# Start of a fused attention and expert kernel: decay tables from an integer power, gap rows by DMA, other order of the first two attention units, last scatter waits on SyncE

## What was changed

`powr`'s first column is made by one instruction on the bits of w as an integer (subtract a constant, multiply by -64) in place of the reciprocal, the six squarings and a copy. `w`, `u` and the first four `tt` come with zero (for w: filled) gap rows from DRAM, so the memsets of the gaps and SyncE's waits on them go. The order on PE, DVE and POOL ahead of and in the first unit is another, and so are the numbers of matmuls without use (`fill`) between them. SyncE, not GpSimd, waits for the last scatters.

```diff
+CLEAR_MADE = 13
-N_TABLE_RS = 15
-N_TABLE_KPOW = 18
-N_TABLE = 20
+N_TABLE_RS = 9
+N_TABLE_KPOW = 12
+N_TABLE = 14
+ONE_BITS = 0x3f800000
-KICK = 4
+KICKS = [24, 8, 6]
...
         @block.sync
-            def load_tt(b, n):
+            def load_tt(b, n, high=D):
                 for a in range(2):
-                    sp.dma_start(tt[b][a * HALF:a * HALF + D, :, :, :],
-                                 tt_d[bass.ds(n, 1), a * D:(a + 1) * D, :, :, :].rearrange("o p a q t -> p (o a) q t")).then_inc(tt_in[b], 16)
+                    rows = slice(a * HALF, min(a * HALF + high, HD))
+                    sp.dma_start(tt[b][rows, :, :, :],
+                                 tt_d[bass.ds(n, 1), rows, :, :, :].rearrange("o p a q t -> p (o a) q t")).then_inc(tt_in[b], 16)
...
-            sp.wait_ge(w_gap, 1)
-            for a in range(2):
-                sp.dma_start(w_s[a * HALF:a * HALF + D, :], w_d[a * D:(a + 1) * D, :]).then_inc(w_s_in, 16)
+            sp.dma_start(w_s[:, :], w_d).then_inc(w_s_in, 16)
             for b in range(B):
-                sp.wait_ge(tt_gap[b], 1)
-                load_tt(b, b)
+
+                load_tt(b, b, HALF)
                 load_nn(b, b)
                 if b == 0:
-                    sp.wait_ge(u_gap, 1)
-                    for a in range(2):
-                        sp.dma_start(u_pair[a * HALF:a * HALF + D, :, :], u_d[a * D:(a + 1) * D, :, :]).then_inc(const_in, 16)
+                    sp.dma_start(u_pair[:, :, :], u_d).then_inc(const_in, 16)
...
+            for t in range(TT):
+                sp.wait_ge(scattered[t], 16 * E)
         @block.gpsimd
-            for b in range(2, B):
-                pool.memset(tt[b][0:HALF, :, :, :], 0.0).then_inc(tt_gap[b], 1)
+            pool.memset(ones[:, :], 1.0).then_inc(made, 1)
...
-            pool.wait_ge(scaled, 1)
+            pool.wait_ge(table, N_TABLE_KPOW)
             bonus(0, 0)
-            bonus(0, 1)
             pool.wait_ge(table, N_TABLE)
             updates(0, 0)
+            bonus(0, 1)
             units(0, False)
...
-            for t in range(TT):
-                pool.wait_ge(scattered[t], 16 * E)
         @block.vector
-            dve.memset(w_s[:, :], 1.0).then_inc(w_gap, 1)
-            dve.memset(u_pair[:, :, :], 0.0).then_inc(u_gap, 1)
-            for b in range(2):
-                dve.memset(tt[b][32:HALF, :, :, :], 0.0).then_inc(tt_gap[b], 1)
+            tab(dve.memset(zeros[:, :], 0.0))
             dve.memset(u_ps[:, 0:PAIRS * D], 0.0)
...
-            dve.wait_ge(w_s_in, 32)
-            tab(dve.reciprocal(w_inv[:, 0, :], w_s[:, :]))
-            for k in range(6):
-                tabbed()
-                tab(dve.tensor_tensor(w_inv[:, k + 1, :], w_inv[:, k, :], w_inv[:, k, :], ALU.mult))
+            dve.wait_ge(w_s_in, 16)
+            tab(dve.tensor_scalar(powr[:, :, 0:1].bitcast(i32), w_s[:, :].unsqueeze(2).bitcast(i32),
+                                  float(ONE_BITS + ONE_BITS // HALF), -float(HALF), ALU.subtract, ALU.mult))
             tabbed()
-            tab(dve.tensor_copy(powr[:, :, 0:1], w_inv[:, 6, :].unsqueeze(2)))
-            tabbed()
-            dve.wait_ge(made, 3)
...
             def key_rows_turned():
-                dve.wait_ge(kt_ready, 1)
+                dve.wait_ge(own_ready, 1)
...
                         mask(*one)
+                    if is_first(i) and b == 0:
+                        state_sum(0, 0)
                     if not last or b < B - 2:
                         scale(*two)
...
             scale(0, 0)
             key_rows()
-            dve.wait_ge(made, 13)
+            dve.wait_ge(made, 5)
             mask(0, 0)
+            dve.wait_ge(kt_ready, 1)
+            scale(0, 1)
             key_rows_turned()
-            scale(0, 1)
-            state_sum(0, 0)
             units(0, False)
...
         @block.tensor
-            def front(i, b):
+            def scores(i, b):
-                if is_first(i) and b == 1:
-                    fill(KICK, j)
...
+            def inter(i, b):
...
                     if not end:
-                        front(i + (b + 1) // B, (b + 1) % B)
-                    if not is_first(n):
+                        scores(i + (b + 1) // B, (b + 1) % B)
+                        inter(i + (b + 1) // B, (b + 1) % B)
+                    if is_first(n):
+                        state_update(0, 0)
+                    else:
                         turn(n - 1, (b - 1) % B)
                     back(i, b)
...
-            pe.wait_ge(made, 6)
-            fill(30, 1)
-            front(0, 0)
-            fill(KICK, 1)
-            pe.wait_ge(made, 13)
+            pe.wait_ge(made, 1)
+            fill(KICKS[0], 1)
+            pe.wait_ge(table, N_TABLE_RS)
+            fill(KICKS[1], 1)
+            scores(0, 0)
+            pe.wait_ge(made, 4)
             turn_keys()
-            pe.wait_ge(table, N_TABLE)
-            pe.wait_ge(const_in, 48)
+            inter(0, 0)
+            pe.wait_ge(const_in, 32)
             pe.wait_ge(nn_in[0], 16)
             own_term(0, 0)
-            state_update(0, 0)
+            fill(KICKS[2], 1)
             units(0, False)
```

More of the change, by code:

```diff
@@ L52 @@
 SCALES = sorted(step for step in RAMP_AT if step > 1)
-SEARCH_MADE = 14 + 2 * len(SCALES)
+CLEAR_MADE = 13
+SEARCH_MADE = CLEAR_MADE + 2 * len(SCALES)
 FAR = 9999.0
 CLOSED = 1.0e38
-N_TABLE_RS = 15
-N_TABLE_KPOW = 18
-N_TABLE = 20
+N_TABLE_RS = 9
+N_TABLE_KPOW = 12
+N_TABLE = 14
+ONE_BITS = 0x3f800000
 EARLY = NU - B
@@ L166, in build @@
         w_s = sb("w_s", [HD, PAIRS], f32, att)
-        w_inv = sb("w_inv", [HD, 7, PAIRS], f32, att)
         powr = sb("powr", [HD, PAIRS, P + 1], f32, att)
@@ L233, in build @@
         kt_ready = sem("kt_ready")
-        w_gap, u_gap, tt_gap = sem("w_gap"), sem("u_gap"), [sem(f"tt_gap{b}") for b in range(B)]
         w_s_in = sem("w_s_in")
@@ L365, in _ @@
                 load_expert(i + 1)
+            for t in range(TT):
+                sp.wait_ge(scattered[t], 16 * E)
         @block.gpsimd
         def _(pool):
-            for b in range(2, B):
-                pool.memset(tt[b][0:HALF, :, :, :], 0.0).then_inc(tt_gap[b], 1)
+            pool.memset(ones[:, :], 1.0).then_inc(made, 1)
             pool.memset(ident[:, :], 0.0).then_inc(made, 1)
             pool.memset(causal[:, :], 1.0).then_inc(made, 1)
[L374 to L378, removed]
             for b in range(B):
                 pool.memset(state[b][:, :], 0.0).then_inc(state_ready, 1)
-            pool.wait_ge(made, 7)
+            pool.wait_ge(made, 3)
             pool.affine_select(out=ident[:, :], in_=ident[:, :], compare_op=ALU.not_equal, fill=1.0, base=0,
@@ L386, in _ @@
                                pattern=[[1, P]], channel_multiplier=-1).then_inc(made, 1)
+            pool.memset(before[:, :], 0.0).then_inc(made, 1)
+            pool.memset(ones_but0[:, :], 1.0).then_inc(made, 1)
+            pool.memset(ones48[:, :], 1.0).then_inc(made, 1)
+            pool.wait_ge(made, 8)
             pool.affine_select(out=before[:, :], in_=before[:, :], compare_op=ALU.is_gt, fill=-1.0, base=0,
@@ L406, in _ @@
                 pool.memset(scaled_ones[s][:, :], float(s)).then_inc(made, 1)
-            pool.wait_ge(made, 14 + len(SCALES))
+            pool.wait_ge(made, CLEAR_MADE + len(SCALES))
             for s in SCALES:
@@ L516, in _ @@
             act.sem_inc(out_ready, TT)
-            act.wait_ge(made, 8)
+            act.wait_ge(made, 4)
             act.activation(hot[:, :, :], ident[:, :].unsqueeze(1).broadcast_to([P, NU, P]), ACT.Copy, scale=0.0).then_inc(hot_clear, 1)
@@ L657, in tabbed @@
                 dve.wait_ge(table, ntab[0])
-            dve.memset(w_s[:, :], 1.0).then_inc(w_gap, 1)
-            dve.memset(u_pair[:, :, :], 0.0).then_inc(u_gap, 1)
-            for b in range(2):
-                dve.memset(tt[b][32:HALF, :, :, :], 0.0).then_inc(tt_gap[b], 1)
+            tab(dve.memset(zeros[:, :], 0.0))
             dve.memset(u_ps[:, 0:PAIRS * D], 0.0)
-            dve.wait_ge(w_s_in, 32)
-            tab(dve.reciprocal(w_inv[:, 0, :], w_s[:, :]))
-            for k in range(6):
-                tabbed()
-                tab(dve.tensor_tensor(w_inv[:, k + 1, :], w_inv[:, k, :], w_inv[:, k, :], ALU.mult))
+            for b in range(B):
+                dve.sem_inc(y_stored[b], 16)
+            dve.wait_ge(w_s_in, 16)
+            tab(dve.tensor_scalar(powr[:, :, 0:1].bitcast(i32), w_s[:, :].unsqueeze(2).bitcast(i32),
+                                  float(ONE_BITS + ONE_BITS // HALF), -float(HALF), ALU.subtract, ALU.mult))
             tabbed()
-            tab(dve.tensor_copy(powr[:, :, 0:1], w_inv[:, 6, :].unsqueeze(2)))
-            tabbed()
-            dve.wait_ge(made, 3)
             for p in range(PAIRS):
@@ L747, in units @@
                     if last and b == B - 2:
+                        dve.wait_ge(made, CLEAR_MADE)
                         dve.wait_ge(logit_ready, EARLY)
@@ L1001, in _ @@
             tabbed()
```

(16 more changed lines are left out.)

## The program it belongs to

```python
for t in range(S):
    kt, vt, rt = (k[:, :, t], v[:, :, t], r[:, :, t])
    cur = np.einsum('bhd,bhe->bhde', u[None] * kt, vt)
    y[:, :, t] = np.einsum('bhd,bhde->bhe', rt, state + cur)
    state = w[None, :, :, None] * state + np.einsum('bhd,bhe->bhde', kt, vt)
```

## Baseline

| what | value |
|---|---|
| time before, median of 3 runs | 831.91 us (828.73 to 832.81) |
| profiled execution, time / span | 829.62 us / 827.9 us |
| PE busy over the span | 779.7 us (94%) |
| DVE busy over the span | 531.0 us (64%) |
| first product `kn` (POOL, L419) | starts at 15.15 us, takes 1.37 us |
| PE busy from 20.00 to 25.00 us, 25.00 to 30.00 us | 5.00 us, 5.00 us |
| mean granted PE clock over the span | 0.969 of full speed |

### Profiler output for the unedited kernel

How to read it: one execution, slowest core, us unless ns; L and a number is a source line. 1 busy time by engine, 2 the same in 40 slices (tenths; PEclk the granted TensorE clock), 3 DMA queues, 4 the chain that set the end, 5 groups by cost and what they waited for, 6 DMA issues and landing times.

```text
span 827.9 us, 19301 instructions
## 1 busy us (share of the span) xinstructions
PE 779.7 (94%) x6994; PEld 744.7 (90%) x6994; DVE 531.0 (64%) x1260; ACT 322.1 (39%) x718; POOL 290.9 (35%) x296
## 2 busy tenths in 40 slices
PE   6999995479999999999999999999999999999995
PEld 5989994368999999999999999999999999999995
DVE  7888886677884785479557945794679326821210
ACT  3556655121443145225422542254225424531432
POOL 7666650010363045304520542053216412621332
PEclk8999997589999999999999999999999999999998
DMA  7687754230230022002200310040004002300000
GB/s 198 190 245 221 239 180 183 77 105 1 77 105 30 0 80 101 29 0 102 78 29 0 124 56 29 0 161 20 29 9 172 0 30 77 105 1 29 1 0 29
DMA packets 22132, 65.01 MB, mean 79 GB/s; under 512 B 3664, under 2 KB 6736, under 8 KB 22096
## 3 DMA queue, kind: packets, MB, share of 16 engines
q1 hardware_dynamic: 19024, 55.08, 20.8%
q0 software_dynamic: 3072, 9.44, 3.3%
HBM read 55.07 MB, written 9.44 MB: 78 GB/s over the span
## 4 chain that ended last, share of the span: by engine, by line
PE 86%; DVE 9%; issue 2%; ACT 1%; POOL 1%; DMA 0%; DVEq 0%; ACTq 0%; POOLq 0%; SPq 0%
PE bank L1333 16%; PE bank L1337 15%; PE bank L1334 15%; PE bank L1391 8%; PE bank L1393 8%; PE bank L1392 8%; PE bank L1155 3%; PE bank L1189 3%; PE bank L1164 3%; PE bank L1218 1%; PE bank L1272 1%; PE bank L1205 1%; PE bank L1226 1%; PE bank L1177 1%; DVE hot L858 1%
## 5 line engine op out<-in xcount | busy, mean ns | idle before, releaser
L493 POOL TENSOR_TENSOR h_lo<-sq,h_hi 128x384 fp32r<-128x384 f32 x128 | 152.6, 1195 | 388.3 <-DVE sq L1060 388.1
L1060 DVE SCALAR_TENSOR_TENSOR sq<-bank,relu 128x384 f32<-128x384 f32 x128 | 70.9, 554 | 127.5 <-ACT relu L618 127.5
L618 ACT ACTIVATE relu<-bank 128x384 f32<-128x384 f32 x128 | 63.1, 493 | 197.1 <-PE bank L1337 177.7
L1391 PE MATMUL bank<-m_hi,h_hi 128*128 128x384 f32 x384 | 132.0, 344 | 1.6 <-DVE m_lo L282 1.6
L1333 PE MATMUL bank<-x_hi,m_hi 128*128 128x384 f32 x384 | 130.1, 339 | 0.4
L1393 PE MATMUL bank<-m_hi,h_lo 128*128 128x384 f32 x384 | 129.6, 338 | 0.0
L1337 PE MATMUL bank<-x_hi,m_lo 128*128 128x384 f32 x384 | 129.5, 337 | 0.0
L1392 PE MATMUL bank<-m_lo,h_hi 128*128 128x384 f32 x384 | 129.4, 337 | 0.0
L1334 PE MATMUL bank<-x_lo,m_hi 128*128 128x384 f32 x384 | 129.1, 336 | 0.0
L612 ACT ACTIVATE h_hi<-bank 128x384 fp32r<-128x384 f32 x64 | 31.5, 492 | 182.1 <-PE bank L1337 182.1
L1052 DVE SCALAR_TENSOR_TENSOR h_lo<-bank,h_hi 128x384 fp32r<-128x384 f32 x64 | 35.5, 555 | 74.2 <-ACT h_hi L612 74.2
(11 more groups left out here) (188 smaller groups left out, 1487.4 us busy)
## 6 DMA issues: line engine op xcount, KB each, us to landing
w_raw<-we_in SPq DMA_DIRECT2D x48, 512.0 KB, 5.0
tt<-tt_in SPq DMA_DIRECT2D x48, 192.0 KB, 4.3
nn<-nn_in SPq DMA_DIRECT2D x24, 384.0 KB, 4.0
m_raw<-m_in SPq DMA_DIRECT2D x12, 512.0 KB, 5.7
x_rows<-yrow SPq DMA_DIRECT2D x24, 192.0 KB, 2.4
xg<-x_rows,perm_next POOLq DMA_INDIRECT x24, 5.0
out<-xg,perm_now POOLq DMA_INDIRECT x24, 2.6
w_s<-w_in SPq DMA_DIRECT2D x2, 0.8 KB, 1.6
```

The source lines that it names most:

```text
L493: pool.tensor_tensor(h_lo[g % 3][:, :], sq[g % 2][:, :], h_hi[g % 3][:, :].bitcast(f32), ALU.subtract).then_inc(lo2_ready, 1)
L618: act.activation(relu[:, :], h_ps[g % 3][:, 0:CAP], ACT.Relu).then_inc(relu_ready, 1)
L1060: dve.scalar_tensor_tensor(out=sq[g % 2][:, :], in0=h_ps[g % 3][:, 0:CAP], scalar=0.0, in1=relu[:, :], op0=ALU.max, op1=ALU.mult).then_inc ...
L1391: pe.matmul(acc_ps[t][:, 0:DM], h_hi[r][:, s], m2_hi[:, c:c + DM], start=first, stop=False)
```

## Measured

New time over old: 0.9894, so faster.

The changed kernel took 821.27 us (median of 4 runs, 820.51 to 825.76), the kernel before 832.33 us beside it (4 runs, 828.73 to 832.81). The ratio is 0.9894 with a 95% interval of 0.9852 to 0.9936. In a second measurement it was 0.9915 (0.9885 to 0.9946), with 822.96 against 829.36 us. The ratio is an estimate from the single executions and isn't the quotient of the two medians, which is 0.987 and 0.992. Single executions vary: the kernel before lay between 826.6 and 837.0 us over all runs, so differences of 1 us are read from traces here, not from times.

A forecast was written before the change was run, and what follows sets the result against it. PE was taken as the limit once the units run, so an earlier start reaches the end nearly whole. Terms 2.3 + 2 + 2.3 = 6.6 us, less some for first loads, gave 825.4 us, range 822.3 to 829.2 us (8 in 10).

The forecast's parts named there:

- the term at the end: End of the kernel, behind the start of the last scatter: the changed end gives at most 0.5 us.
- The tables end near 6.0 in place of 8.34 us: Start, DVE's table chain: without clearing and squarings, `kpow` ends near 6.0, not 8.34, us, a gain of 2.3 us.
- The last table product and the small step before it: Start, DVE's tables: GpSimd waits until the third product is done, 1 us, and 1 us more from small steps ahead.
- The second unit no longer waits for `kn` and the first update: Second unit's scores, no longer behind `kn`, first update and fills: 2 to 3 us, starting near 12 us; third near 17.
- the three terms: Start of the kernel: earlier tables, table product with small steps, and second unit's dropped waits, 2.3 + 2 + 2.3 = 6.6 us.
- A similar dip of the clock: First units: clock was 0.61 between 15 and 20 us; a similar dip expected, so nothing from it in the sum.
- the strongest way to the other side: Start: new PE pauses bring half clock 10 us more, late `tt`, `nn` loads; all 6.6 us lost, 834 us; slower 0.04.

## Afterwards

### Why the prediction was right in direction and short in size

The prediction was 825.4 us, 6.5 us less than before, with 822.3 to 829.2 us as the range. The measured ratios, 0.9894 (0.9852 to 0.9936) and 0.9915 (0.9885 to 0.9946), are 7 to 9 us of 832. Put on the 831.91 us from which the prediction started they give 823.1 and 824.8 us, inside the range; the first median itself, 821.27 us, lies 1.0 us below it. The direction and most of the path were right. The size of the term at the end was not, what DVE's scaled `r` takes behind GpSimd in the second unit was left out, and of the reason for one term at the start only half was shown.

The main cause of the measured outcome is that TensorE (PE) reaches its steady work earlier, by earlier tables and another order of the first work together: the fourth attention unit's scores start at 24.0 us in place of 29.0 (25.0 in a second trace of the same kernel). From there PE is busy for nearly all of the stretch to 100 us in both kernels (74.3 of 75 us before, 74.9 after) and carries the gain on: the last scatter starts at 814.6 in place of 820.8 us. The second cause is the end of the span, 1.9 us.

- *The tables end near 6.0 in place of 8.34 us, 2.3 us.* Right, and a little short. They end at 5.6 us, and the first scaled unit starts at 6.2 in place of 8.8 us, now bound by the load of `tt`, for which it waits 0.65 us. With the new tables and gap rows alone, in the old order, the third and fourth unit start 2.8 us earlier and the ratio is 0.9952 (0.9912 to 0.9992). With reciprocal and squarings put back into the changed kernel the tables came 1.5 us later, the first scaled unit 0.9 us, and the ratio was 0.9924 (0.9889 to 0.9960): most of the gain stands without the integer power.
- *The last table product and the small step before it gain 2 us, because GpSimd now waits.* The size was right: 1.73 us became 0.74, and the small step 1.25 became 0.29. The reason was only half right. With GpSimd let go as early as before in the changed kernel, nothing moved (second unit at 11.9 us in both), as GpSimd was busy with constants until 8.2 us and its product then came 0.16 us behind DVE's. With the new tables in the old order GpSimd's came 0.08 us ahead, and DVE's kept its 1.73 us. So what counts is which of the two starts first; the wait makes that sure.
- *The second unit no longer waits for `kn` and the first update, 2 to 3 us, and starts near 12 us; the third near 17.* The second unit started at 11.84 us, 6.5 us earlier, as the sum of the three terms had it. The third started at 17.8 and 18.7 us, since DVE's scaled `r` was held by GpSimd's products for 1.75 and 2.43 us, where it takes 0.68 us alone, and PE waited 1.66 and 2.34 us for it (1.1 and 1.7 us of that are the holding, the rest is PE ahead of DVE's work). The prediction had this contention only among the tables, not where the new order made it again. The wait is what took back the gain from 6.5 us at the second unit to 5.0 and 4.1 us at the fourth, where the prediction carried 6.6 us to the end.
- *A similar dip of the clock, so nothing from it.* Right in size: the stretch at low clock cost about 1.6 us ahead of the third unit before and 1.5 us behind it after. But it was the term that everything hung on, since the new order holds its gain only at full clock. With the old tables under the new order PE paused 2.3 us behind its fills, ran at a granted clock of 0.50 from 10 to 20 us, the third unit came at 26.7 us and the ratio was 1.0002 (0.9968 to 1.0036). With 18 more fills in that pause it came at 21.5 us, and the ratio was 0.9926 (0.9895 to 0.9957), though the two were timed on different occasions and their own medians, 828.20 and 826.54 us, are only 1.7 us apart. With 16 fills fewer in the changed kernel it came at 23.1 us, and the ratio was 0.9943 (0.9901 to 0.9985). So the strongest way to the other side that the prediction named, PE at half clock behind new pauses, was a real one: what kept it away was 24 fills that last until the early tables are done (5.9 against 5.6 us). Its price of 834 us doesn't fit its own words, though: giving back all 6.6 us ends at 832. At full clock the two parts nearly add up at the third unit: 2.8 us by the tables alone, 2.8 by the order alone with the 18 more fills (24.3 to 21.5), 5.6 to 6.5 us by both.
- *The end gives at most 0.5 us.* This is the step that failed. With SyncE's wait in place of GpSimd's as the only edit, the stretch from the last scatter's start to the end of the span fell from 7.1 to 5.2 us, and it was 5.15 to 5.22 us in each of the eight traces of kernels with that edit. The term is 1.9 us. The prediction also misread the row: the end lay 7.07 us behind the start of the last scatter and 6.1 us behind its end. The row shows what runs before the wait, not what comes after it.

That the number came near is partly luck. The sum, 2.3 + 2 + 2.3, holds nothing for the end, so it missed 1.9 us there, and it had 1.6 to 2.5 us too much at the start (6.6 against 5.0 and 4.1 us at the fourth unit); the two misses nearly cancel.

Left open: 1.2 us of the profiled 8.1 arise after the fourth unit, no more than this stretch varies from trace to trace (789.8 to 792.0 us), the integer power's own worth in the time lies inside the intervals, and why GpSimd's last wait costs 1.9 us more no run shows.

### What to carry to other kernels

Where several engines build up the first unit of work, move the first real work earlier only together with something that keeps TensorE active up to it: compare when the fills end with when their successor is released, since with a pause of 2.3 us there the third unit came 5.2 us later than with fills in most of it. Try the wait for the last DMAs on SyncE rather than on GpSimd, and price a wait by the stretch from its start to the end of the span. When an elementwise instruction on VectorE takes more than its time alone, look at what GpSimd ran in that stretch before blaming the instruction.

### What the runs showed of the hardware

- A last wait for indirect DMAs on GpSimd made the span 1.9 us longer than the same wait on SyncE (7.07 and 7.10 against 5.15 to 5.22 us).
- DVE's held instruction does not get its turn at each end of a GpSimd instruction: with three of them in a row it took 3.38 us in place of 0.68 (it had started behind the first and ahead of the other two), and in two executions of one program 1.75 and 2.43 us.
- The granted clock in the windows can mislead in the first microseconds. In the changed kernel with 8 in place of 24 fills it reads 1.00 from 5 to 20 us, while the 16 score matmuls took 2.08 us, as long as at 0.50 in the changed kernel with the old tables put back; there the duration decides. One window of the run with 8 fills:

```profile
10.00:15.00 5.00, 5.00 (x42) 3.87 (x41) 3.05 (x6) 1.20 (x6) 0.55 (x2) 1.00 1.05 302
```
